# Attention over clusters: centroid logits moved in among the transposes of three steps, with the raw loads half a pair earlier

### What does this kernel compute?

```python
# q, k, v: (2, 8, 768, 64); centroids: (8, 16, 64)
q_assign = argmax(einsum('bhsd,hcd->bhsc', q_n, c_n), axis=-1)
k_assign = argmax(einsum('bhsd,hcd->bhsc', k_n, c_n), axis=-1)
mask = q_assign[:, :, :, None] == k_assign[:, :, None, :]
scores = where(mask, q @ k.T / 8, -1e9)
attn = softmax(scores, axis=-1)
out = attn @ v          # then two mixture layers, untouched by the change
```

### What does the change do?

The logits of pair `m` are 12 groups (6 tiles of keys, 6 of queries). Four go into step 11 of pair `m-2`, four into step 0 of pair `m-1` and four into step 1 of it. In each of these steps one group stands ahead of each of the three transposes into bank 5, and one behind the last. The raw keys and queries that the logits read are therefore loaded at the end of `pair_loads(m-2)` and no longer at the start of `pair_loads(m-1)`. The loops are cut one pair shorter, and the last two pairs are written out. Pairs 0 and 1 keep their logits.

```diff
-        def steps(emit, tail=lambda t: None, opening=1):
+        def steps(emit, tail=lambda t: None, opening=1, closing=1):
...
-                with eng.Fori(opening, NP - 1) as it:
+                with eng.Fori(opening, NP - closing) as it:
...
+        def two_more(m):
+
+            return not isinstance(m, int) or m + 2 < NP
...
             def pair_loads(m, nxt):
 
                 first = isinstance(m, int) and m == 0
-                if nxt and not first:
-                    load_raw(m + 1)
...
                 if nxt:
                     low_rows_copy(m + 1, 0)
                     mask_copy(m + 1, 0)
+                    if two_more(m):
+                        load_raw(m + 2)
                 pv_copy(m, 0, 0)
...
-            def logits(m, which):
+            def logits(m, which, tiles=range(QT)):
...
-                for t in range(QT):
+                for t in tiles:
...
+                    beside = {}
+                    if nxt and two_more(pair) and s == 11:
+                        beside = {3 + i: (pair + 2, 0, (i,)) for i in range(4)}
+                    if nxt and s == 0 and not second(pair + 1):
+                        beside = {3: (pair + 1, 0, (4,)), 4: (pair + 1, 0, (5,)), 5: (pair + 1, 1, (0,)), 6: (pair + 1, 1, (1,))}
+                    if nxt and s == 1 and not second(pair + 1):
+                        beside = {3 + i: (pair + 1, 1, (2 + i,)) for i in range(4)}
                     pe.wait_ge(exp_done, g1 + 1)
                     for a in range(2):
                         at_least(pe, pt_lo, 2 * g1 + a - 1)
                         for k in range(3):
+                            if 3 * a + k in beside:
+                                logits(*beside[3 * a + k])
                             last = pe.transpose(ps[:, 4 + a, k * P:(k + 1) * P],
                                                 Pb[:, t1 % 2, a, k * P:(k + 1) * P], ident[:])
                         last.then_inc(probs_T, 1)
+                    if 6 in beside:
+                        logits(*beside[6])
...
-                if nxt and s in (0, 1) and not second(pair + 1):
-                    logits(pair + 1, s)
...
-            steps(emit, first_hidden)(pe)
+            steps(emit, first_hidden, closing=2)(pe)
```

More of the change, by code:

```diff
@@ L285, in run @@
                         emit(pair, s, True, True)
-                with eng.Fori(opening, NP - 1) as it:
+                with eng.Fori(opening, NP - closing) as it:
                     for s in range(2 * QT):
                         emit(it, s, True, True)
-                for s in range(2 * QT):
-                    emit(NP - 1, s, True, False)
+                for pair in range(NP - closing, NP):
+                    for s in range(2 * QT):
+                        emit(pair, s, True, pair < NP - 1)
                 for t in range(QT):
@@ L545, in _ @@
             pair_loads(1, True)
-            with sp.Fori(2, NP - 1) as m:
+            with sp.Fori(2, NP - 2) as m:
                 pair_loads(m, True)
+            pair_loads(NP - 2, True)
             pair_loads(NP - 1, False)
@@ L635, in _ @@
             FILLED = 3
-            def logits(m, which):
+            def logits(m, which, tiles=range(QT)):
                 tile = raw_of(m)[which]
-                wait_raw(pe, m, which)
-                if which == 0:
+                if tiles[0] == 0:
+                    wait_raw(pe, m, which)
+                if which == 0 and tiles[0] == 0:
                     if isinstance(m, int) and m == 0:
@@ L652, in logits @@
                                      start=True, stop=True)
-                last.then_inc(logits_done, 1)
+                if tiles[-1] == QT - 1:
+                    last.then_inc(logits_done, 1)
             def onehot_transposes(m):
```

### Where does the old version spend its time?

The page is one execution under the profiler, slowest core; times in us unless marked ns, Lnnn a source line. Parts: engine busy times, 40 slices in busy tenths (PEclk is TensorE's granted clock), DMA queues, the critical chain, the costliest instruction groups (busy, mean ns, idle before and its releaser), DMA issues.

```text
span 1511.6 us, 23542 instructions
## 1 busy us (share of the span) xinstructions
PE 1506.4 (100%) x7834; PEld 1350.5 (89%) x7834; DVE 1033.8 (68%) x1730; ACT 559.4 (37%) x1115; POOL 572.2 (38%) x415
## 2 busy tenths in 40 slices
PE   9999999999999999999999999999999999999999
PEld 8999998888888898899898999989889998989898
DVE  8888888999889554565656565655655565555655
ACT  7888898778676311111111111111111111111111
POOL 5466652100002249844324344262442433434310
PEclk9999999999999999999999999999999999999999
DMA  6777764000001001011011010110101101101002
GB/s 156 196 179 196 196 165 151 0 1 1 1 15 42 29 14 43 15 56 43 15 42 43 28 43 14 42 56 14 42 14 42 42 28 42 38 18 56 14 15 84
DMA packets 77296, 84.28 MB, mean 56 GB/s; under 512 B 7296, under 2 KB 55712, under 8 KB 77216
## 3 DMA queue, kind: packets, MB, share of 16 engines
q1 hardware_dynamic: 77216, 83.33, 20.0%
HBM read 54.65 MB, written 3.19 MB: 38 GB/s over the span
## 4 chain that ended last, share of the span: by engine, by line
PE 99%; DVE 1%; ACT 0%; POOL 0%; issue 0%; POOLq 0%; DVEq 0%; ACTq 0%
PE ps L952 12%; PE ps L953 12%; PE ps L951 11%; PE ps L793 9%; PE ps L791 9%; PE ps L792 9%; PE ps L691 4%; PE ps L707 4%; PE ps L830 3%; PE ps L831 3%; PE ps L739 3%; PE ps L738 3%; PE ps L832 3%; PE ps L740 3%; PE ps L673 2%; PE ps L674 2%
## 5 line engine op out<-in xcount | busy, mean ns | idle before, releaser
L1571 DVE SCALAR_TENSOR_TENSOR acc<-ps,gate,acc 128x512 f32<-128x512 f32 x371 | 278.1, 750 | 186.1 <-PE ps L953 186.1
L953 PE MATMUL ps<-w2h,hl 128*128 128x512 f32 x742 | 289.7, 390 | 0.0
L952 PE MATMUL ps<-w2l,hh 128*128 128x512 f32 x742 | 289.6, 390 | 0.0
L951 PE MATMUL ps<-w2h,hh 128*128 128x512 f32 x742 | 288.6, 389 | 0.0
L1171 ACT ACTIVATE hh<-ps 128x384 fp32r<-128x384 f32 x256 | 119.6, 491 | 339.5 <-PE ps L793 216.3
L1224 ACT ACTIVATE p1s<-ps 128x384 f32<-128x384 f32 x58 | 28.6, 492 | 472.1 <-PE ps L793 472.1
L1527 DVE SCALAR_TENSOR_TENSOR hl<-ps,hh 128x384 fp32r<-128x384 f32 x256 | 141.3, 553 | 87.9 <-ACT hh L1171 81.6
L953 PEld LDWEIGHTS ps<-w2h,hl 128*128 128x128 f32 x742 | 139.3, 188 | 29.1
L952 PEld LDWEIGHTS ps<-w2l,hh 128*128 128x128 f32 x742 | 139.2, 188 | 28.0
L951 PEld LDWEIGHTS ps<-w2h,hh 128*128 128x128 f32 x742 | 139.3, 188 | 27.7
L1781 POOL TENSOR_SCALAR w1h<-raw 128x1792 fp32r<-128x1792 f32 x28 | 47.7, 1702 | 287.0 <-PE ps L793 286.6
(11 more groups left out here) (210 smaller groups left out, 3146.9 us busy)
## 6 DMA issues: line engine op xcount, KB each, us to landing
raw<-in_w SPq DMA_DIRECT2D x64, 256.0 KB, 3.3
raw<-in_w SPq DMA_DIRECT2D x32, 512.0 KB, 3.4
K<-KH SPq DMA_DIRECT2D x30, 192.0 KB, 2.9
Q<-QH SPq DMA_DIRECT2D x30, 192.0 KB, 3.6
win_raw<-in_w_in SPq DMA_DIRECT2D x16, 256.0 KB, 4.2
Kraw<-in_kT SPq DMA_DIRECT2D x8, 384.0 KB, 3.2
Qraw<-in_qT SPq DMA_DIRECT2D x8, 384.0 KB, 4.1
vraw<-in_v SPq DMA_DIRECT2D x8, 384.0 KB, 4.4
```

Of the source, the lines that this page charges most:

```text
L951: pe.matmul(o, lh, w2hi[:, fh, :], start=(fh == 0), stop=False)
L952: pe.matmul(o, lh, w2lo[:, fh, :], start=False, stop=False)
L953: last = pe.matmul(o, ll, w2hi[:, fh, :], start=False, stop=(fh == 1))
L1571: dve.scalar_tensor_tensor(out=acc[:, tt, :], in0=y, scalar=g, in1=acc[:, tt, :], op0=ALU.mult, op1=ALU.add).then_inc(y_added, 1)
```

### How long did it take before?

| what | value |
|---|---|
| time, median of 3 (lowest to highest) | 1513.69 us (1512.89 to 1513.85) |
| the profiled execution: its time, its span | 1513.41 us, 1511.6 us |
| busy share of the span: PE, DVE, ACT, POOL | 100%, 68%, 37%, 38% |
| DVE, tenths busy in the first 6 of 40 slices | 8 8 8 8 8 8 |
| logits (L650), starts in the span | 5.7 to 191.6 us |
| one pair's step 0 to the next pair's step 0 | 127.17 to 156.00 us |
| raw keys, issue to landing (384 KB, median) | 3.2 us |
| last mask copy for the next pair, issued | 148.58 us, 1.23 us for two |

### Faster or slower?

About level: a run takes 0.28% more time than it did.

The changed kernel took 1517.83 us (median of 9 runs, 1517.13 to 1518.53), the kernel before 1513.69 us. The ratio is 1.0028, with a 95% interval of 1.0018 to 1.0038: slower by about 4.1 us. The span of the profiled execution went from 1511.6 to 1515.9 us.

A forecast was written before the change was run, and what follows sets the result against it. TensorE was taken to bound the attention part, VectorE close behind. Per pair, +0.4 us from the delayed maximum less 0.2 and 0.1 us of filled waits gave +0.1 us, 0.6 us in all: 1514.3 us, range 1510.0 to 1518.0.

The forecast's parts named there:

- The likeliest case: Whole kernel: net +0.1 us per pair, 0.6 us in all, giving 1514.3 us; within 0.2% had chance 0.53.
- an outcome that had been given a chance of 0.26: Whole kernel: the changed kernel slower than the kernel before by over 0.2%.
- the prediction's own two rivals: Whole kernel: logits soak up VectorE waits, 1509.5 us; or keys land late, up to 1 us per pair, 1519 us.
- Logits are not hidden among transposes: TensorE: spreading logits among transposes removes none of them, so their 2.5 us per pair stay on the path.
- The argmax starts 0.7 us later, and so do the low parts: VectorE, after the query logits' step: scores end about 1.2 us later, argmax and low parts some 0.7 us later.
- Of this 0.4 us reach TensorE, since VectorE has gaps further on: Of the 0.7 us VectorE delay, some 0.4 us reach TensorE, because VectorE has later gaps of 0.47 and 0.29 us.
- The wait of 0.2 us in step 11, the last of a pair, is filled by the logits: TensorE, last step of a pair: moved logits fill a wait of about 0.2 us, a gain.
- The keys land just in time: Raw keys: issued near 150 us, landing 3.2 us later, about 0.7 us before the first moved logits.
- the two steps behind it: TensorE, the two steps after a pair's last step: a gain of perhaps 0.1 us.
- The rival of the prediction: Logits beside transposes soak up most VectorE waits, delayed maximum costs nothing: 0.7 us less per pair, 1509.5 us; no separate chance.

### Why was the prediction right in its range, and wrong in the size?

The measured 1517.83 us lie in the forecast range of 1510.0 to 1518.0 us, near its upper end. The likeliest case was 1514.3 us, 0.6 us slower; it was 4.1 us slower, an outcome that had been given a chance of 0.26. That the time fell inside owes something to luck: two terms of the sum were off to the slow side, by 0.9 us per pair together, one by 0.2 us to the other, and 0.2 us more in all would have left the range. The range also left out the prices of the prediction's own two rivals (1509.5 and 1519 us). Below, steps are those of a pair of heads, numbered 0 to 11; six pairs make logits for a later one inside them.

**The main cause.** The query logits no longer stand behind the scores of step 1 but ahead of them. The scores, which TensorE had finished 1.25 us before the end of that step, now end with it. VectorE, in its program order, takes their maximum before it does the argmax and the low parts of the next probabilities, and TensorE may not write its next transposes to PSUM bank 4 before the first of these are out. In the pair that was read, the low parts came 2.12 us after the start of step 2 where they had come after 1.37 us, and TensorE's weight loads waited 0.82 us. Steps 2 and 3 became 0.64 and 0.11 us longer; over the six pairs it was 0.75 to 0.77 us together. With only the four groups of step 1 put back behind the scores, the changed kernel took 1514.71 us against 1513.89 us for the kernel before on that chip, and step 2 was 2.09 us again. With only the query logits of the old kernel moved ahead of its scores, that kernel took 1517.62 us against 1513.95 us. So one turned order, by itself, makes a loss of the size that was measured, and undoing it takes back at least three quarters of it.

**Logits are not hidden among transposes: right.** The forecast was that their 2.5 us per pair stay on TensorE's path. Steps 11, 0 and 1 took 9.04 us together before and 9.06 us after. What it missed is small and goes both ways. A transpose and two logit instructions take about 0.285 us when they alternate (starts at 131.43, 131.72 and 132.00 us), against 0.32 us by the spacings that they have in blocks (three transposes from 130.96 to 131.29 us, 0.11 us each; twelve logit instructions in 1.25 us, 0.104 us each). With the waits of the first logits made ahead of the transposes and the centroid column fixed, the three steps took 8.72 us, and with the same spread but nothing among the transposes 8.98 us, so that the interleaving gave back some 0.3 us per pair, where the forecast had put 0.1 us. The Trainium skill, "TensorE: Matmul & The Clock Gate", section "Back-to-back issue gap", says that in a stream of weight loads and matmuls the spacing is set by both together, and gives about 81 ns for 128 columns. The trace agrees that the columns of the matmul alone do not set it, since a logit instruction of 32 columns takes as long as a transpose of 128, both behind a weight load of 128x128; but its spacing is 104 to 110 ns, in float32, and the measurement decides here.

**The argmax starts 0.7 us later, and so do the low parts: right.** By the traces it was 0.77 and 0.75 us after the start of step 2.

**Of this 0.4 us reach TensorE, since VectorE has gaps further on: wrong, and the main error of size.** All of it arrived: 0.75 us in steps 2 and 3 of each pair. The idle gaps of VectorE of 0.47 and 0.29 us in steps 5 and 6, which were to absorb the delay, are still in the trace of the changed kernel, as 0.46 and 0.29 us. They lie two and three steps behind the place where TensorE waits. By then TensorE has stood still already, and what it lost is not given back: from step 4 to step 10 the steps are as long as before. Slack can absorb a delay only between its cause and the first wait of the engine that bounds.

**The wait of 0.2 us in step 11, the last of a pair, is filled by the logits: wrong.** The first logits stand in the program behind both waits of TensorE for the low parts in that step, the one for bank 4 and the one for bank 5, and in the trace they start only once both are over, so they do not use them. The gap became larger instead, 0.51 us ahead of the weights of the first logits: behind these waits come the logits' own waits, whose values depend on the loop, and a column worked out in a register (110 ns each time in the trace). With both taken out from behind them the gap was 0.15 us, and step 11 lasted 3.05 us and not 3.40 us. The kernel took 1516.97 us, which by itself is hardly clear of the noise. How much of the 0.35 us are the waits and how much the register work is not shown. In the first pair, where these are constants, the changed kernel has no such gap. This second cause ate up what the interleaving gave: for the term where the forecast had put 0.2 us of gain, the traces show 0.35 us of loss.

**The keys land just in time: right.** They were issued at 153.80 us, took 3.1 us, and the logits that read them came at 157.98 us, 1.1 us later. With the earlier loads and the longer code alone the kernel took 1514.41 us, a ratio of 1.0003 (0.9994 to 1.0012).

**The sum over the pairs.** In one pair the forecast was +0.4 us for the maximum, -0.2 us for the wait in step 11 and -0.1 us for the two steps behind it, +0.1 us in all; the traces show about +0.75, +0.35 and -0.3 us, and the pair went from 28.83 to 29.61 us. Over the kernel, six pairs with 0.75 us from the delayed maximum are 4.5 us; five with about 0.35 us from the waits and register work of the logits are 1.8 us; the interleaving returns six times about 0.32 us, 1.9 us. That makes 4.4 us, where the medians differ by 4.1 us and the spans of the profiled executions by 4.3 us.

**The rival of the prediction,** that logits beside the transposes soak up the waits on VectorE (0.7 us less per pair), fell: the waits of the weight loads on the low parts rose from 4.2 to 7.6 us between 40 and 215 us. The Trainium skill, "Perfetto Trace Analysis", section "Optimization Strategy", reads a gap that comes back in the same place on the engine that should be saturated as a possible lack of SBUF or PSUM for the next tile. That would fit here, since the 0.82 us stand in front of the transposes into bank 4, which have no second bank; no run here gave them one, so it is not shown.

### What carries over to other kernels?

Work of the bounding engine whose result is needed only later belongs behind the work that another engine takes up first, not ahead of it: inside a step of the same length (3.47 us), the order of twelve logits and a block of scores alone was worth 3.7 us here. Before filling a wait with other work, look where the wait stands in the program; what comes after it in order cannot fill it, and here its own waits and register work were no longer hidden (0.35 us in step 11). When a delay is set against slack, ask whether the slack lies before the first wait of the bounding engine.

### What did the runs show of the hardware beyond what was expected?

Work of TensorE's sequencer was free when it was queued behind a run of matmuls, as in step 0 of the kernel before and in the kernel with the logits spread over three steps behind the scores, where no gap is seen at the logits although the register work (110 ns each) is there. Behind a semaphore wait that had just ended, with only three transposes in the array, the gap ahead of the same logits was 0.51 us, and 0.15 us without their waits and register work. Two logit instructions and one transpose, each with its own weight load, took about 0.285 us when they alternated and 0.32 us by their spacings in blocks of their own kind, 10% more; no run tells why.
